# Key stacks kept in SBUF across tiles instead of a split written to DRAM and read back

### What does this kernel compute?

```python
scores = scale * np.matmul(q, k.transpose(0, 1, 3, 2))
keep = is_global | is_local
scores = np.where(keep, scores + bias, -1000000000.0)
a = np.exp(scores - np.max(scores, axis=-1, keepdims=True))
a = a / (np.sum(a, axis=-1, keepdims=True) + 1e-09)
x = heads_merged(np.matmul(a, v))
h = x @ moe_w_in
x = np.maximum(0.01 * h, h) @ moe_w_out
h = x @ moe2_w_in
P = a[0] + a[1] * h + a[2] * h**2 + a[3] * h**3
Q = 1.0 + np.abs(b[0]) * np.abs(h) + np.abs(b[1]) * h**2
out = (P / (Q + 1e-06)) @ moe2_w_out
```

### What was edited?

The DRAM scratch is gone. For each pair j from 20 on, keys and queries of its tile are loaded from the inputs into both row halves of `raw` (two slots in turn). ScalarE rounds all rows into the stack, and VectorE overwrites rows 64 to 127 of the keys with the low part; queries get a high stack and a low stack, each with both row halves alike. `k_stack` holds, for each of the 4 head pairs, two halves of 128 columns: the tile's own keys and the tile's before, and the own keys of each tile alternate between them, so that the tile before stays where it is. Its first 32 columns are overwritten with the 32 first keys, copied by ScalarE from the other half (from the third tile of a batch on, in the second batch). The loads for the values follow the same order of halves, and so does the table of distances, whose swapped form is copied by DMA. The first stacked tile also loads and splits the keys before it. One more block of weights is requested ahead. The number and shapes of matmuls stay the same.

```diff
--- before.py
+++ after.py
@@ -37,11 +37,10 @@
     AHEAD = FIRST + KD
     OFFSET = FIRST + 1
     OVER = PAIRS - OFFSET + 1
-    UNITS = NT - TIL
     W = 2 * P
     COUNTS_DONE = 4
     DISTANCES_DONE = COUNTS_DONE + 4
-    EARLY_WEIGHTS = 6
+    EARLY_WEIGHTS = 7
     assert H * D == DM and NGLOB + REACH == P and FIRST == NF
     SLOPES = [2.0 ** (-8.0 * (h + 1) / H) for h in range(H)]
     SCALE = float(D) ** -0.5
@@ -61,17 +60,23 @@
 
         return 6 + j % 2 if j < AHEAD else 7
 
-    def splits_at(n):
-
-        return 1 if n == 1 else 1 + n // KD if n and n % KD == 0 and 1 + n // KD < UNITS else None
-
     def ends_block(n):
 
         return n > LAG and (n - LAG) % NF == 0 and n != STEPS + LAG
 
-    def half0(j):
-
-        return 0 if tile_of(j // KD)[1] else 1
+    def own_half(i):
+
+        return i % 2 if i > TIL else 1
+
+    def halves(j):
+
+        i = j // KD
+        return (0, 1) if tile_of(i)[1] else (own_half(i),)
+
+    def half_cols(j, n=P):
+
+        first, last = halves(j)[0], halves(j)[-1]
+        return slice(first * n, (last + 1) * n)
 
     with ExitStack() as ctx:
         def sb(name, shape, dt):
@@ -94,7 +99,7 @@
         g_lo = sb("g_lo", [P, GRING, 512], F32R)
 
 
-        k_stack = sb("k_stack", [P, 2, 2, 2, W], F32R)
+        k_stack = sb("k_stack", [P, KD, 2, 2, P], F32R)
         q_stack = sb("q_stack", [P, 2, 2, P], F32R)
         pt_hi = sb("pt_hi", [P, 2, 512], F32R)
         pt_lo = sb("pt_lo", [P, 2, 512], F32R)
@@ -131,14 +136,13 @@
         x_all = cut(11264, 2, P)
 
 
-        raw = [cut(4608, KD, P), cut(5120, KD, P)]
-        raw_glob = cut(5120, KD, NGLOB)
-        part_high = [cut(3072, KD, P), cut(3584, KD, P)]
-        high_glob = cut(3584, KD, NGLOB)
-        part_low = [cut(4096, KD, P), cut(5632, KD, P)]
-        low_glob = cut(5632, KD, NGLOB)
-        k_split = nc.dram_tensor("k_split", [B, KD, 2, D, 2, 2, S], F32, kind="Internal").ap()
-        q_split = nc.dram_tensor("q_split", [B, KD, 2, D, 2, S], F32, kind="Internal").ap()
+        raw = cut(4608, 2, 4, P)
+
+        def raw_reach(hp):
+
+            return cut(5632 + hp * W if hp < 2 else 3072 + (hp - 2) * W, 2, P)
+
+        swapped = [cut(3072, 6, W), cut(5632, 2, W)]
 
         tmp = [w_raw[:, NF - 1 - i // 2, i % 2 * 512:i % 2 * 512 + 3 * P] for i in range(6)]
 
...
@@ -227,28 +233,28 @@
 
         block = ctx.enter_context(nc.Block())
 
-        def window(t):
-
-            own = [(1, 0, P * t, P)]
-            return [(0, 0, 0, NGLOB), (0, NGLOB, P * t - REACH, REACH)] + own if t else own
+        def window(i):
+
+            t, own = tile_of(i)[1], own_half(i)
+            reach = [(1 - own, 0, 0, NGLOB), (1 - own, NGLOB, P * t - REACH, REACH)] if t else []
+            return reach + [(own, 0, P * t, P)]
 
         def key_window(t):
 
             return [(0, 0, NGLOB), (NGLOB, P * t - REACH, REACH + P)] if t else [(P, 0, P)]
 
-        def stack_fills(j):
-
-            same_slot = [tile_of(m // KD)[1] for m in range(AHEAD + (j - AHEAD) % 2, j + 1, 2)]
-            return sum(3 if t else 2 for t in same_slot)
-
-        def stores(u):
-
-            return 16 + 12 * u
+        def raw_fills(j):
+
+            return sum(8 if m // KD == TIL + 1 else 4 for m in range(AHEAD + (j - AHEAD) % 2, j + 1, 2))
+
+        def key_parts(j):
+
+            return j - AHEAD + 1 + min(j - AHEAD + 1, KD)
 
         def fills(i):
 
             same_slot = [tile_of(m)[1] for m in range(i % 2, i + 1, 2)]
-            return sum(1 + len(key_window(t)) for t in same_slot), sum(len(window(t)) for t in same_slot)
+            return sum(1 + len(key_window(t)) for t in same_slot), sum(len(window(m)) for m in range(i % 2, i + 1, 2))
 
 
         @block.sync
@@ -263,59 +269,34 @@
                     sp.dma_start(k_in[:, i % 2, :, c0:c0 + n], k[b_].rearrange("g p s -> p g s")[:, :, k0:k0 + n]
                                  ).then_inc(qk_in[i % 2], 16)
 
-            def load_raw(u):
-
-                b_, t = tile_of(TIL + u)
+            def load_raw(j):
+
+                i, hp = divmod(j, KD)
+                b_, t = tile_of(i)
                 tok = slice(P * t, P * t + P)
-                if u == 0:
+                if j < AHEAD + 2:
                     sp.wait_ge(s_ready, 2 * FIRST)
                 else:
-                    sp.wait_ge(kq_lo_done, 2 * u)
-                sp.dma_start(raw[0], k[b_].rearrange("g p s -> p g s")[:, :, tok]).then_inc(raw_in, 16)
-                if u == 0:
-                    sp.dma_start(raw_glob, k[b_].rearrange("g p s -> p g s")[:, :, 0:NGLOB]).then_inc(raw_in, 16)
-                else:
-                    sp.dma_start(raw[1], q[b_].rearrange("g p s -> p g s")[:, :, tok]).then_inc(raw_in, 16)
-
-            def store_keys(u, parts, cols):
-                b_ = tile_of(TIL + u)[0]
-                for h in range(2):
-                    rows = slice(h * D, (h + 1) * D)
-                    for hl in range(2):
-                        for copy in range(2):
-                            sp.dma_start(k_split[b_, :, copy, :, h, hl, cols].rearrange("g d s -> d g s"),
-                                         parts[hl][rows]).then_inc(kq_stored, 16)
-
-            def store_split(u):
-
-                b_, t = tile_of(TIL + u)
-                tok = slice(P * t, P * t + P)
-                sp.wait_ge(kq_lo_done, 2 * u + 1)
-                store_keys(u, (part_high[0], part_low[0]), tok)
-                sp.wait_ge(kq_lo_done, 2 * u + 2)
-                if u == 0:
-                    store_keys(u, (high_glob, low_glob), slice(0, NGLOB))
-                    return
-                for h in range(2):
-                    rows = slice(h * D, (h + 1) * D)
-                    for hl, part in enumerate((part_high[1], part_low[1])):
-                        sp.dma_start(q_split[b_, :, hl, :, h, tok].rearrange("g d s -> d g s"),
-                                     part[rows]).then_inc(kq_stored, 16)
-
-            def load_stacks(j):
-
-                i, hp = divmod(j, KD)
-                b_, t = tile_of(i)
-                if hp == 0:
-                    sp.wait_ge(kq_stored, 16 * stores(i - TIL))
-                if j >= AHEAD + 2:
-                    sp.wait_ge(s_ready, 2 * (j - 1))
-                keys = k_stack[:, j % 2].bitcast(F32).rearrange("p h l c -> p (h l) c")
-                split = k_split[b_, hp].rearrange("c d h l s -> (c d) (h l) s")
-                sp.dma_start(q_stack[:, j % 2].bitcast(F32), q_split[b_, hp, :, :, :, P * t:P * t + P].rearrange("l d h s -> (l d) h s")
-                             ).then_inc(kq_in_s[j % 2], 16)
-                for c0, k0, n in key_window(t):
-                    sp.dma_start(keys[:, :, c0:c0 + n], split[:, :, k0:k0 + n]).then_inc(kq_in_s[j % 2], 16)
+                    sp.wait_ge(q_lo_done, j - AHEAD - 1)
+                if i == TIL + 1 and hp >= 2:
+                    sp.wait_ge(s_ready, 2 * AHEAD)
+                k2, q2 = (x[b_, hp].rearrange("(h d) s -> d h s", h=2) for x in (k, q))
+                for copy in range(2):
+                    rows = slice(copy * D, (copy + 1) * D)
+                    sp.dma_start(raw[rows, j % 2, 0:2], k2[:, :, tok]).then_inc(raw_in[j % 2], 16)
+                    sp.dma_start(raw[rows, j % 2, 2:4], q2[:, :, tok]).then_inc(raw_in[j % 2], 16)
+                    if i == TIL + 1:
+                        for c0, k0, n in ((0, 0, NGLOB), (NGLOB, P * t - REACH, REACH)):
+                            sp.dma_start(raw_reach(hp)[rows, :, c0:c0 + n], k2[:, :, k0:k0 + n]
+                                         ).then_inc(raw_in[j % 2], 16)
+
+            def swap_tables():
+
+                sp.wait_ge(k_lo_done, key_parts(AHEAD + KD - 1))
+                for part, heads in zip(swapped, (slice(0, 6), slice(6, 8))):
+                    for half in range(2):
+                        sp.dma_start(part[:, :, half * P:(half + 1) * P],
+                                     tables[1][:, heads, (1 - half) * P:(2 - half) * P]).then_inc(swapped_in, 16)
 
             def load_values(i):
                 b_, t = tile_of(i)
...
@@ -366,26 +347,23 @@
                 load_queries_and_keys(4)
                 load_weights(0, 3)
                 load_values(4)
-                load_raw(0)
+                load_raw(AHEAD)
+                load_raw(AHEAD + 1)
                 load_weights(0, 4)
                 load_values(TIL + 1)
                 load_weights(0, 5)
+                load_weights(0, 6)
                 sp.wait_ge(table_done, H)
-                load_raw(1)
-                store_split(0)
-                store_split(1)
-                for j in range(AHEAD, PAIRS):
+                for j in range(AHEAD + 2, PAIRS):
                     i, hp = divmod(j, KD)
-                    load_stacks(j)
-                    f = j - AHEAD + EARLY_WEIGHTS
+                    load_raw(j)
+                    f = j - AHEAD - 2 + EARLY_WEIGHTS
                     if f < NF:
```

(137 more changed lines are left out.)

1 line of the change is left out of this document (removed).

### What did one profiled run look like?

One profiled execution on the slowest core, in us unless ns is written; L12 is line 12 of the kernel. 1 busy time (PEld: TensorE's weight loads), 2 busy tenths in 40 slices (PEclk: granted clock), 3 DMA queues, 4 the chain that ended last, 5 costly groups with the idle time before them and its releaser, 6 DMA issues.

```text
span 660.1 us, 9357 instructions
## 1 busy us (share of the span) xinstructions
PE 618.6 (94%) x2900; PEld 504.5 (76%) x2900; DVE 423.4 (64%) x922; ACT 351.3 (53%) x749; POOL 462.7 (70%) x598
## 2 busy tenths in 40 slices
PE   3896549999999999999999999999999999999996
PEld 2565438887888888888888888888888888888885
DVE  4773215666576666554222239988888888888885
ACT  4674115445455555443222237666676666776664
POOL 5676607888887887887666676777777777766652
PEclk9999769999999999999999999999999999999999
DMA  7662689889867867401333220000010000100001
GB/s 174 183 191 66 131 207 263 240 192 276 204 161 172 195 179 166 119 17 36 97 95 96 97 95 1 0 1 0 1 65 0 1 0 1 52 13 2 0 1 64
DMA packets 113750, 63.65 MB, mean 96 GB/s; under 512 B 22560, under 2 KB 108064, under 8 KB 113696
## 3 DMA queue, kind: packets, MB, share of 16 engines
q1 hardware_dynamic: 113696, 63.01, 36.2%
HBM read 47.52 MB, written 15.47 MB: 95 GB/s over the span
## 4 chain that ended last, share of the span: by engine, by line
PE 80%; DVE 6%; SPq 5%; DMA 3%; POOL 2%; issue 2%; ACT 1%; DVEq 0%; ACTq 0%
PE ps L668 36%; PE ps L699 35%; SPq L286 3%; PE ps L599 3%; POOL arena L494 2%; PE ps L583 2%; PE ps L611 2%; DMA k_stack<-k_split 1%; PE ps L568 1%; DVE arena L1020 1%; DVE arena L1032 1%; DMA q_split<-arena 1%; DMA w_raw<-in_moe_w_in_dram 1%; PE ps L624 1%; PE ps L625 1%
## 5 line engine op out<-in xcount | busy, mean ns | idle before, releaser
L668 PE MATMUL ps<-xT_hi,wi_hi 128*128 128x512 f32 x384 | 151.9, 396 | 12.9 <-DVE g_lo L1081 11.4
L668 PE MATMUL ps<-xT_hi,wi_lo 128*128 128x512 f32 x384 | 153.9, 401 | 0.0
L668 PE MATMUL ps<-xT_lo,wi_hi 128*128 128x512 f32 x384 | 152.1, 396 | 0.0
L485 POOL TENSOR_TENSOR wo_lo<-w_raw,wo_hi 128x512 fp32r<-128x512 f32 x96 | 125.2, 1305 | 8.0
L474 POOL TENSOR_TENSOR wi_lo<-w_raw,wi_hi 128x512 fp32r<-128x512 f32 x96 | 124.4, 1296 | 7.9
L483 POOL TENSOR_SCALAR wo_hi<-w_raw 128x512 fp32r<-128x512 f32 x96 | 59.6, 621 | 52.7 <-PE ps L699 52.7
L668 PEld LDWEIGHTS ps<-xT_hi,wi_hi 128*128 128x128 f32 x384 | 73.2, 191 | 28.9 <-issue 9.7
L469 POOL TENSOR_SCALAR wi_hi<-w_raw 128x512 fp32r<-128x512 f32 x96 | 59.8, 623 | 47.5 <-PE ps L668 45.3
L1081 DVE TENSOR_TENSOR g_lo<-ps,g_hi 128x512 fp32r<-128x512 f32 x96 | 65.9, 686 | 32.9 <-ACT g_hi L886 32.6
L886 ACT ACTIVATE g_hi<-ps 128x512 fp32r<-128x512 f32 x96 | 57.8, 602 | 52.4 <-DVE ps L1075 44.5
L494 POOL TENSOR_SCALAR arena<-arena,stats 128x256 f32<-128x256 f32 (+1 forms) x96 | 43.7, 461 | 57.9 <-DVE stats L1055 57.7
(11 more groups left out here) (80 smaller groups left out, 1085.6 us busy)
## 6 DMA issues: line engine op xcount, KB each, us to landing
k_stack<-k_split SPq DMA_DIRECT2D x24, 448.0 KB, 4.6
w_raw<-in_moe_w_in_dram SPq DMA_DIRECT2D x32, 256.0 KB, 3.4
w_raw<-in_moe_w_out_dram SPq DMA_DIRECT2D x32, 256.0 KB, 3.9
k_split<-arena SPq DMA_DIRECT2D x64, 128.0 KB, 3.0
q_split<-arena SPq DMA_DIRECT2D x28, 128.0 KB, 2.5
q_stack<-q_split SPq DMA_DIRECT2D x28, 128.0 KB, 2.6
arena<-in_q_dram SPq DMA_DIRECT2D x12, 256.0 KB, 4.4
arena<-in_v_dram SPq DMA_DIRECT2D x12, 256.0 KB, 4.3
```

The costliest lines, as they stand in the source:

```text
L485: pool.tensor_tensor(wo_lo[:, n % 2], src, wo_hi[:, n % 2].bitcast(F32), ALU.subtract).then_inc(wo_lo_done, 1)
L668: mm = pe.matmul(dst, ws[:, n % 2, w], xs[:, kd, tok], start=i == 0, stop=i == 3 * KD - 1)
```

### How fast was the old version?

| What | Value |
|---|---|
| Median of 3 runs | 664.11 us (662.81 to 664.61) |
| Profiled execution, its own time | 661.94 us |
| Its span | 660.1 us |
| PE busy | 618.6 us (94%) |
| DVE, ACT, POOL busy | 423.4, 351.3, 462.7 us |
| Mean granted TensorE clock | 0.981 |
| hidden1, 128x512 on ACT, and its leaky maximum on DVE (L1075), mean | about 0.6 us; 687 ns |
| g_hi (L886, ACT) and g_lo (L1081, DVE), mean | 602 ns; 686 ns |
| PE idle in front of L668, waiting for g_lo | 11.4 us in 2 waits, the longest 7.1 us |
| PE idle in front of L583, waiting for the load of k_stack | 8.5 us in 1 wait |

### What happened to the run time?

The edit saved 3.4% of the run time.

The changed kernel takes 642.35 us (median of 4 runs, 640.24 to 643.61), the kernel before 664.36 us in the same comparison (662.81 to 666.89). The ratio is 0.966, with a 95% interval of 0.962 to 0.970: 22.0 us less. The forecast was 16.6 us less, 647.5 us, with a range from 642 to 654.

What follows compares the result with a forecast made beforehand. TensorE was taken to wait for operands through the DRAM round trip before the first stacked scores. 664.1 us minus 19 for that trip plus 2.5 for attention-step splits gave 647.5 us, range 642 to 654.

Steps and rivals of the forecast that it cites:

- the DRAM round trip of the first stacked tile: Between the last early value product (61.1 us) and first stacked scores (95.2 us): split, stores, reload in sequence; removal saves 19 us.
- Its terms for the time before them: Left before the scores: rest of product_in(1), hidden-to-g_lo chain, in(2), out(0), in(3) at 2.7 us each, 1 to 3 us clock.
- the chain from the hidden units to g_lo: Before the first stacked scores: about 3 us remaining, four operations of 0.6 to 0.7 us.
- the falling clock: Before the first stacked scores after the change: 1 to 3 us for a clock that falls in remaining idle time.
- 19: Microseconds removed, all on the path, by the first stacked scores starting near 76 us instead of 95.2.
- the split at 62.6 us: After the last early value product: 0.64 us, the only compute in the chain; the rest DMA issues and landings.
- the term for the attention steps: In 28 attention steps, added key and query splits, 16 with a global-key copy overrunning about 0.1 us; 2.5 us charged in all.
- The slack that the forecast worried about: In attention steps: transposes start 0.35 us after scaling ends; a 0.51 us ScalarE operation should overrun it in steps with the copy.
- The forecast's own terms: Whole kernel: 664.1 us, minus 19 for the round trip, plus 2.5 for the attention steps, given as 647.5.
- The raw copies: Attention steps: 4 to 8 small DMAs per pair, issued at about 0.6 us each, might land late.
- The strongest counter-case: Every attention step waits 0.8 us for keys, 22 us against 19, about 667 us; slower by over 0.3% had chance 0.03.
- The MLP phase: Behind the attention steps: a plain row of 2.72 us blocks that only shifts.

### Why the time fell by 22 us, and where the prediction missed

**The main cause was foreseen: the DRAM round trip of the first stacked tile.** With only that trip left out of the old kernel, and all later ones kept, it took 642.27 us, the same as the changed kernel's 642.35 us, against 663.44 us with it. The forecast expected the first stacked scores near 76 us instead of 95.2, and they came at 77.6. Its terms for the time before them came out close. For the chain from the hidden units to g_lo, the low part of their activation, it had 3 us; TensorE waited 3.1 us, and the wait ended with GpSimd's split of the input weights, 0.2 us after g_lo was ready (66.51 and 66.34 us). For the falling clock it had 1 to 3 us; the product into the hidden units of step 2 took 5.49 us and the product out of those of step 0 took 2.99, instead of 2.72 each, 3.0 us more together. Of the 1.3 us by which the gain there fell short of 19, 1.1 us is that the last early value product started later than in the profiled execution before. This start lies anywhere from 60.9 to 62.8 us in the eight profiled executions, and differs by 1.0 us between two with the same code up to there.

Two things inside this step were not as the forecast read them. It called the split at 62.6 us the only piece of compute in the chain. There are six pieces, 4.0 us together, and three of them belong to a second split, for the keys and queries of the first stacked tile (chain of waits before, behind the split at 62.59):

```profile
63.25 0.78 DVE arena L1026
64.03 0.63 DVE arena L1029
...
77.98 0.64 ACT arena L818
78.64 0.69 DVE arena L1026
79.33 0.60 DVE arena L1032
```

- The wait was double. ScalarE works in program order, and that second split stood 12.1 us behind the first one's stores; the hidden units behind it were late by that, and TensorE waited 7.1 us for g_lo before it ever came to wait 8.5 us for the reload. With the reload's wait alone taken away, and the stores kept, the kernel took 657.06 us in its one execution: 6 of 21 us. (No run takes away ScalarE's wait alone.)
- About half of the path was issue. Some 0.62 us pass for each of 28 small stores on the one queue, about 17 us of the 33 us between the last early value product and the scores. These are the two groups of stores on the queue's timeline:

```profile
65.69 19.24 SPq L286 DMA_DIRECT2D k_split<-arena  x24
84.97 2.63 SPq L302 DMA_DIRECT2D q_split<-arena  x4
```

The landing of the last key store before the second split took 2.0 us, that of the last query store 2.5 us. The Trainium skill, "DMA: Bandwidth & Descriptors", section "Anatomy of one DMA", puts a fixed cost near 2.0 us on a DMA, most of it the receipt of the write; that is given for GpSimd's path, and the landings seen here on the other queue agree.

**The step that failed was the term for the attention steps.** The forecast charged 2.5 us there for the new splits and credited nothing for what the change takes out. Measured from the first to the last stacked scores, this stretch became 3.0 us shorter, 192.0 us instead of 195.0. Both halves of the term were off.

The charge was too large, and in other steps than it said. In the 16 steps with a copy of the global keys, which the forecast saw overrun by 0.1 us each, the step stayed at 7.11 to 7.17 us, but for the end of a block. That step grew by 0.9 us, and two steps of the first stacked tile, where the keys before the tile are split too, by 0.5 us together: 1.4 us in all. With the key splits and the copies left out for 24 of the 28 pairs the kernel took 641.74 us instead of 642.35, which is no measurable difference. In that execution the block end fell from 8.41 to 7.69 us, and the stretch from the second scores on by 0.4 us. The other steps pay nothing since ScalarE's new operations (0.25 and 0.42 us) run while it would wait for VectorE's scores, and move the exponentials by 0.16 us only. In the kernel before, ScalarE was idle for 0.32 us at that place, waiting for VectorE, and the forecast did not count this.

The slack that the forecast worried about was real but just enough. It read 0.35 us from the end of the scaling to the transposes. Their weight load, which needs the scaled probabilities, began 0.12 us after the scaling ended (at 214.18 us):

```profile
214.30 0.58 PEld L599 LDWEIGHTS ps<-ident,arena 128*128 128x128 f32 x4
```

With the key split of ScalarE done twice, 0.42 us more in each step, the kernel took 650.94 us, 8.6 us more, and a step with a copy passed on 0.39 of the 0.42 us.

**Two terms were left out of the sum, both in favour of the change.**

- The half clock that a wait leaves behind. Before, TensorE's clock was still at 1.2 GHz when the stacked scores began at last, and the first 12 product matmuls behind them took 4.14 us instead of 2.75. The first step after them was 9.14 us long, after the change 7.44: 1.7 us. The forecast charged the clock to the time in front of the scores after the change, but not to the time behind them before it.
- The old splits. In each of four steps of the attention stretch the two 512-column low splits of VectorE, 0.87 and 1.78 us, stood in front of the scores and made the step 7.64 us instead of 7.12. With the second of them cut to 8 of 128 columns (it then took 1.28 us instead of 1.78) those steps fell to 7.12 to 7.16 us. That is 2.1 us which the change took away by splitting 256 columns a pair in each step instead. How much of the 2.1 us reaches the end is less sure than the length of the steps: the whole run with that cut gained 1.0 us (0.3 to 2.1), and the kernel with only the first round trip left out, which keeps the four long steps, has the same median as the changed kernel (642.27 and 642.35 us).

Together the attention stretch is 3.0 us shorter, where the forecast had it 2.5 us longer. Of that difference of 5.5 us, 1.1 us is the charge, 3.8 us are the two missing terms, and about 0.5 us small savings elsewhere. Less the 1.3 us ahead of the first scores and the 0.3 us of a longer rest, it makes 3.9 of the 5.4 us by which the time fell further than predicted (22.0 against 16.6). The rest is the difference between the medians (22.0 us) and the two profiled spans (20.3 us). The forecast's own terms add up to 647.6 us, not 647.5, which changes nothing.

**What was rightly left small.** The early request for weights brings nothing: with one block fewer ahead the kernel took 641.56 us. The raw copies came in time: neither TensorE nor ScalarE, which reads them, waits for a DMA in the attention steps. The strongest counter-case, late keys in every step, did not arise. The MLP phase only shifted, 370.2 us behind the last stacked scores against 369.8.

### What carries over to other kernels?

When a buffer goes through DRAM, look not only at who waits for the reload but at every engine that must wait for the stores in its program order: here that engine was on the path of unrelated work, and making the reload early gave less than a third of the gain (6 of 21 us). Work put in front of a critical operation on an engine was free as long as the engine would have waited there, and the room has to be measured up to the weight load of the transposes, not to their matmul (0.05 us against 0.18 here). Count what a change takes out of the steady steps as carefully as what it puts in, and compare step lengths one by one: a few steps of 7.64 among steps of 7.12 tell what an average hides, and two steps that differ by 0.7 and 0.4 us can cancel in a sum.

### What did the runs show of the hardware?

- VectorE's subtraction with two inputs in SBUF is held by GpSimd's work, whatever its own size. Cut from 512 to 32 columns it took 1.27 or 1.28 us in five of six cases. Each time GpSimd's subtraction of 1.6 us had started 0.38 us earlier, and VectorE's ended 0.05 us after it (217.89 and 217.84 us in one case). The sixth took 0.38 us, and it too ended 0.04 us after a GpSimd operation (104.71 and 104.67 us). The 512-column form took 0.68 us at best in the kernel before, with nothing on GpSimd beside it, and 1.78 us in the median. The Trainium skill, "SBUF — State Buffer", section "SBUF: two separate sides", says that the two engines share a port pair that one of them holds for the whole instruction while the other is blocked, for a VectorE operation with two SBUF inputs against a GpSimd operation that reads SBUF. The trace agrees, with the blocked operation ending 0.05 us after the holder.
- The query split of the changed kernel, 256 columns and two SBUF inputs, took 0.79 us in the median, where the fastest took 0.42 us. Those of about 0.79 us start some 0.1 us after a split on GpSimd. Those of 0.42 us start first, and then it is the split on GpSimd that takes longer, 0.88 us instead of 0.62.
- In the kernel before, the granted clock was 0.5 in three stretches of 6.8, 6.8 and 10.2 us, which began at 65.2, 78.8 and 89.1 us; TensorE had been idle since 62.4, 75.0 and 86.7 us. After the change there was one of 6.8 us at the first of these places, and with the first round trip left out of the old kernel one of 3.4 us. With the later key splits left out of the changed kernel there was none, although TensorE had waited 3.1 us there as well. The 12 matmuls behind this wait took 5.49, 4.61 and 3.02 us in these three, so the clock alone moves this product by 2.5 us from one execution to another.
- The last 12 matmuls of the kernel took 3.00 to 3.02 us in three of the eight profiled executions and 4.58 to 4.60 us in the other five, where the clock was lower. That is 1.6 us more that varies between executions.
